# Joining the local and strided value products of attention in one slot, and turning the next rows earlier

### What is the reference?

```python
scores = scale * np.matmul(q, k.transpose(0, 1, 3, 2))
mask_local = (rel >= 0) & (rel < 32)
mask_strided = (rel >= 0) & (pos[None, :] % 32 == pos[:, None] % 32)
masks = [mask_local if h < 4 else mask_strided for h in range(8)]
scores = np.where(masks, scores, -1e9)
x = softmax(scores) @ v                       # (B, S, H * D)
xk = mu_k * x + (1 - mu_k) * x_prev           # x_prev: x one position earlier
xr = mu_r * x + (1 - mu_r) * x_prev
x = sigmoid(xr @ w_r) * (np.maximum(xk @ w_k, 0) ** 2 @ w_v)
h = np.maximum(x @ w_in, 0)
out = (h * sigmoid(conv3(h, conv_w))) @ w_out  # conv3: 3 taps along the positions, per channel
```

### Which lines change?

For the halves that joined() names, the local values move from slot 8 to slot 12, directly ahead of the strided ones on TensorE; the strided values go to the upper half of the same PSUM banks (from column 256), so that both blocks can stand there at once, and both copies out wait for the end of both blocks. In those passes mix_k of the local tiles moves from slot 10 to 13 and its low part from slot 12 to 15 (those of the strided tiles stay in slots 14 and 16), and the four turns of the next raw rows from slots 12, 14, 16, 18 to 6, 7, 10, 11.

```diff
--- before.py
+++ after.py
@@ -65,9 +65,12 @@
 
 
     PLAN = ((1, 2, 4, 8), (4, 5, 9, 12))
+    JOINED = ((1, 2, 4, 12), (4, 5, 9, 12))
     SECOND = ((2, 3, 5, 7), (5, 6, 9, 11))
     TURN = (1, 3)
-    MIX_LOCAL, MIX_STRIDED = 10, 14
+    MIX, MIX_JOINED = (10, 14), (13, 14)
+    LOW, LOW_JOINED = (12, 16), (15, 16)
+    TURNS, TURNS_JOINED = (12, 14, 16, 18), (6, 7, 10, 11)
 
     RING = 3
     GRING = 3
@@ -349,14 +352,25 @@
         def residues(tile):
             return min(THREE, STRIDE - THREE * tile)
 
+        def joined(h):
+
+            return 2 <= h < NH - 1
+
         def of_slot(h, step, slot):
-            return [i for i, at in enumerate(SECOND if h == 1 else PLAN) if at[step] == slot]
-
-        def strided_out(c, pairs, which):
+            plan = SECOND if h == 1 else JOINED if joined(h) else PLAN
+            return [i for i, at in enumerate(plan) if at[step] == slot]
+
+        def strided_column(h):
+
+            return BANK // 2 if joined(h) else 0
+
+        def strided_out(h, pairs, which):
 
             r0, r1 = (THREE * SET_S, STRIDE) if which else (0, THREE * SET_S)
             bank = values_bank(0, which)
-            src = ps[:, bank + pairs[0]:bank + pairs[-1] + 1, 0:JH * (r1 - r0)].rearrange("p a (r j) -> p a r j", j=JH)
+            c, x0 = h % 2, strided_column(h)
+            src = ps[:, bank + pairs[0]:bank + pairs[-1] + 1, x0:x0 + JH * (r1 - r0)]
+            src = src.rearrange("p a (r j) -> p a r j", j=JH)
             dst = xT[:, PAIRS + pairs[0]:PAIRS + pairs[-1] + 1, 1:1 + S].rearrange("p a (j r) -> p a r j", r=STRIDE)
             return src, dst[:, :, r0:r1, JH * c:JH * c + JH]
 
@@ -642,7 +656,7 @@
 
                 wait(pe, maxed, tiles_at(h + 1))
                 if n != block_at(0, 1):
-                    wait(pe, o_copied, n)
+                    wait(pe, o_copied, block_at(h) if joined(h) else n)
                 p = n % 2
                 if kind == LOC:
 
@@ -673,7 +687,7 @@
                             for tile in two:
                                 which, at = set_of(kind, tile)
                                 nq = JH * residues(tile)
-                                o0 = JH * THREE * at
+                                o0 = strided_column(h) + JH * THREE * at
                                 for hh in range(HG):
                                     pair, x = divmod(hh, 2)
                                     g = group_of(hh, which)
@@ -1049,7 +1063,7 @@
                     if slot >= 1:
                         mlp(h, slot - 1)
                     if h < NH - 1:
-                        for t0, at in ((0, MIX_LOCAL), (PAIRS, MIX_STRIDED)):
+                        for t0, at in zip((0, PAIRS), MIX_JOINED if joined(h + 1) else MIX):
                             if slot == at + 1:
                                 high_xk(h + 1, t0)
                                 high_xk(h + 1, t0 + 1)
@@ -1242,7 +1256,7 @@
             def copy_out(h, i):
                 n, c = block_at(h, i), h % 2
                 kind, first, tiles = blocks(h)[i]
-                wait(dve, o_done, n + 1)
+                wait(dve, o_done, block_at(h + 1) if joined(h) else n + 1)
                 for which in range(2):
                     t0, t1 = (split_of(kind), TILES_L if kind == LOC else TILES_S) if which else (0, split_of(kind))
                     if max(t0, first) >= min(t1, first + tiles):
@@ -1253,7 +1267,7 @@
                         src = ps[:, bank:bank + PAIRS, 0:Q * (t1 - t0)]
                         dst = xT[:, 0:PAIRS, x0:x0 + Q * (t1 - t0)]
                     else:
-                        src, dst = strided_out(c, range(PAIRS), which)
+                        src, dst = strided_out(h, range(PAIRS), which)
                     copied = nc.vector.tensor_copy(dst, src)
                 copied.then_inc(o_copied, 1)
 
@@ -1426,17 +1440,19 @@
                         dve.wait_ge(w1_loaded[i], 16)
                         nc.vector.tensor_copy(hi, raw_w).then_inc(w1_hi_dve, 1)
                     if ahead:
-                        for t0, at in ((0, MIX_LOCAL), (PAIRS, MIX_STRIDED)):
+                        for t0, at, low in zip((0, PAIRS), MIX_JOINED if joined(h + 1) else MIX,
+                                               LOW_JOINED if joined(h + 1) else LOW):
                             if slot == at:
                                 mix_k(h + 1, t0)
                                 mix_k(h + 1, t0 + 1)
-                            if slot == at + 2:
+                            if slot == low:
                                 low_xk(h + 1, t0)
                                 low_xk(h + 1, t0 + 1)
                     if slot in (14, 16, 18):
                         gate_v(h, (slot - 14) // 2)
-                    if h < NH - 2 and slot in (12, 14, 16, 18):
-                        turn(h + 2, h % 2, (slot - 12) // 2)
+                    turns = TURNS_JOINED if joined(h + 1) else TURNS
+                    if h < NH - 2 and slot in turns:
+                        turn(h + 2, h % 2, turns.index(slot))
                     if not ahead:
                         if 5 <= slot < 5 + len(PIECES):
                             k = slot - 5
```

### What did one profiled run look like?

How to read it: one execution, slowest core, us unless ns; L and a number is a source line. 1 busy time by engine, 2 the same in 40 slices (tenths; PEclk the granted TensorE clock), 3 DMA queues, 4 the chain that set the end, 5 groups by cost and what they waited for, 6 DMA issues and landing times.

```text
span 514.6 us, 15233 instructions
## 1 busy us (share of the span) xinstructions
PE 506.7 (98%) x6109; PEld 467.8 (91%) x6109; DVE 374.1 (73%) x895; ACT 313.7 (61%) x834; POOL 136.5 (27%) x170
## 2 busy tenths in 40 slices
PE   8899999999999999999999999999999999999997
PEld 6577999999999999999999999898998899889985
DVE  4769986775766667657575499699689918986990
ACT  3479379098197296295493484378378527855752
POOL 8029984262022361022372251600000000000000
PEclk9899999999999999999999999999999999999999
DMA  9983334354243253242213604122204020410003
GB/s 200 241 247 55 68 85 69 62 161 64 52 101 73 86 122 60 77 68 60 79 48 109 265 5 160 70 103 105 83 2 161 15 89 1 160 71 14 1 1 102
DMA packets 102171, 46.24 MB, mean 90 GB/s; under 512 B 91476, under 2 KB 91604, under 8 KB 102100
## 3 DMA queue, kind: packets, MB, share of 16 engines
q1 hardware_dynamic: 97150, 37.62, 28.4%
q0 software_dynamic: 2208, 6.98, 3.8%
q10 hardware_dynamic: 2742, 0.66, 0.8%
HBM read 32.26 MB, written 12.98 MB: 88 GB/s over the span
## 4 chain that ended last, share of the span: by engine, by line
PE 82%; DVE 10%; ACT 4%; issue 3%; DVEq 0%
PE ps L911 20%; PE ps L757 7%; PE ps L758 7%; PE ps L759 7%; PE ps L854 6%; PE ps L856 6%; PE ps L857 6%; PE ps L808 5%; PE ps L809 5%; PE ps L810 5%; PE ps L620 2%; PE ps L682 2%; ACT sm L946 2%; PE ps L743 1%; PE ps L663 1%
## 5 line engine op out<-in xcount | busy, mean ns | idle before, releaser
L550 POOL TENSOR_TENSOR k_lo<-k,k_hi 128x288 fp32r<-128x288 f32 x64 | 59.5, 938 | 118.7 <-ACT k_hi L969 118.7
L808 PE MATMUL ps<-k_hi,wb_hi 128*128 128x288 f32 x256 | 76.1, 297 | 0.0
L809 PE MATMUL ps<-k_lo,wb_hi 128*128 128x288 f32 x256 | 75.5, 295 | 0.0
L810 PE MATMUL ps<-k_hi,wb_lo 128*128 128x288 f32 x256 | 75.4, 295 | 0.0
L854 PE MATMUL ps<-x_hi,wi_hi 128*128 128x288 f32 x224 | 66.1, 295 | 1.1 <-DVE x2s L1325 1.0
L757 PE MATMUL ps<-xk_hi,wa_hi 128*128 128x288 f32 x224 | 67.0, 299 | 0.0
L856 PE MATMUL ps<-x_lo,wi_hi 128*128 128x288 f32 x224 | 66.3, 296 | 0.0
L758 PE MATMUL ps<-xk_lo,wa_hi 128*128 128x288 f32 x224 | 66.1, 295 | 0.0
L759 PE MATMUL ps<-xk_hi,wa_lo 128*128 128x288 f32 x224 | 66.0, 295 | 0.0
L911 PE MATMUL ps<-wb_hi,g_hi 128*128 128x512 f32 x144 | 56.9, 395 | 0.0
L911 PE MATMUL ps<-wb_lo,g_hi 128*128 128x512 f32 x144 | 56.9, 395 | 0.0
(11 more groups left out here) (130 smaller groups left out, 1265.7 us busy)
## 6 DMA issues: line engine op xcount, KB each, us to landing
x_raw<-x2d SPq DMA_DIRECT2D x12, 576.0 KB, 5.6
x2d<-xt POOLq DMA_DIRECT2D x8, 576.0 KB, 3.8
out_dram<-ob SPq DMA_DIRECT2D x16, 256.0 KB, 2.1
raw<-in_q_dram SPq DMA_DIRECT2D x96, 36.0 KB, 1.9
raw<-in_k_dram SPq DMA_DIRECT2D x96, 36.0 KB, 1.9
x2d<-x2s SPq DMA_DIRECT2D x4, 576.0 KB, 3.7
wk_raw<-in_moe_w_k_dram SPq DMA_DIRECT2D x4, 512.0 KB, 7.7
wv_raw<-in_moe_w_v_dram SPq DMA_DIRECT2D x4, 512.0 KB, 6.2
```

Source lines behind the costliest of these rows:

```text
L550: nc.gpsimd.tensor_tensor(k2_lo[:, m], k2[:, m % K2RING], k2_hi[:, m].bitcast(F32), ALU.subtract).then_inc(k2_done, 1)
L808: nc.tensor.matmul(dst, wb_hi[:, f, cols], k2_hi[:, f, :], start=(f == 0), stop=False)
L809: nc.tensor.matmul(dst, wb_hi[:, f, cols], k2_lo[:, f, :], start=False, stop=False)
L810: mm = nc.tensor.matmul(dst, wb_lo[:, f, cols], k2_hi[:, f, :], start=False, stop=(f == FT - 1))
```

### How fast was the old version?

| what | value |
|---|---|
| median of 3 runs (lowest, highest) | 517.0 us (515.27, 518.3) |
| profiled execution: its time, its span | 516.37 us, 514.6 us |
| granted TensorE clock, mean of the span | 0.997 of full speed |
| PE, DVE, ACT, POOL busy, share of the span | 98%, 73%, 61%, 27% |
| chain that ended last | PE 82%, DVE 10%, ACT 4%, issue 3% |
| pass over the second half, TensorE: local values, strided values, first matmul of the next pass | 80.66 us, 88.58 us, 102.40 us |
| raw rows (36 KB a transfer), issue to landing | 1.9 us, median |

### What happened to the run time?

Run time went up by 3.6%.

The changed kernel takes 535.7 us (median of 6 runs, 534.46 to 537.68) against 516.9 us for the kernel before (6 runs, 515.27 to 519.41). The ratio is 1.036, 95% interval 1.033 to 1.040. The profiled execution has a span of 532.6 us, 18.0 us more than before, at a mean granted TensorE clock of 0.983. PE is busy for 514.4 us (97%), DVE for 69%.

A forecast was written before the change was run, and what follows sets the result against it. TensorE was taken to bound the whole stretch. Joining -1.7 us, VectorE's waits +2.0 us and some tenths for missed waits made +0.7 us: 517.7 us, no measurable change, range 515.0 to 521.0 us.

The forecast's parts named there:

- a gain of 1.7 us for joining the runs: On TensorE, local run directly ahead of the strided one: one pair of edges less in each of five halves, about 1.7 us.
- a loss of about 2 us for VectorE's waits: Second half's pass: early turns wait for raw rows, VectorE ends near 105.6 us, xk needed at 103.6 us; about 2 us lost.
- The wait of 1.5 us forecast for slot 12: Second half's pass: VectorE turns the third half's strided probabilities late, so TensorE waits some 1.5 us in slot 12.
- the edges of a run: On TensorE, changes between large and small matmuls at a run's start and end; 0.35 us taken for a pair.
- the slower case: Strided rows land later still, two passes wait 3 us each, lower TensorE clock after idle time: 522 us; slower had chance 0.28.

### Why was the prediction wrong?

The prediction was 517.7 us with no measurable change, from a gain of 1.7 us for joining the runs and a loss of about 2 us for VectorE's waits. The kernel became 18.8 us slower, 535.7 us. **The main cause is the joined run on TensorE: up to 264 small matmuls in a row use up the instructions faster than they arrive. With TensorE's local values alone moved back to slot 8 the kernel took 520.6 us, with everything else of the change in place.** (The change moved the local values from slot 8 to slot 12, so that no large matmuls stand between them and the strided ones; a slot has 12 large matmuls.) Told by what was put back, and each kernel against the kernel before measured with it, the 18.8 us are some 11.3 us for the unbroken run (12 large matmuls put between its two parts: 7.5 us left; 9.0 us between the two spans), 5.5 us for the empty slot 8 (local values back there: 2.0 us left), and 2 us for the early turns (turns put back as well: nothing left that can be measured). Put back in the changed kernel itself, the turns gave some 4 us.

- **"VectorE's early turns wait for the raw rows and the pass over the second half loses about 2 us": right on VectorE, only in part on TensorE.** VectorE waited as forecast: its turn of the strided rows started at 95.48 us (forecast 95.4), and its last low part of xk ended at 105.1 us (forecast 105.6). The next pass began 1.8 us late, but only in part for this reason. TensorE stood 0.51 us for that piece of xk and 0.91 us for ScalarE. With the turns alone put back the pass was still 0.8 us longer than in the kernel before, so about 1.0 us of the 1.8 is theirs. The wait of 1.5 us forecast for slot 12 did not come. VectorE had turned the probabilities by 88.9 us, and the strided values, now behind the local ones, started at 89.64 us. With TensorE's local values back in slot 8 that wait was there, 0.77 us, and the whole kernel lost 0.41%, some 2 us. So the agreement of 1.8 with 2 is partly luck. What was missed besides is a second effect. VectorE came late into the third half's pass and passed this on to ScalarE, which made TensorE wait 1.74 us in slot 8 there, with the lower clock behind it; with the turns put back its wait in that pass was 1.05 us, without a fall of the clock.

- **"Joining takes the edges of a run away, 0.35 us in each of five passes": the failed step.** The saving was priced from the edges alone, and the run was taken to go on at its pace whatever its length. In the kernel before no run of small matmuls had more than 176, and a run of 88 takes 1.07 us, 12 ns a matmul. TensorE's instructions come in packets of 16 KB, one for about 127 matmuls, which at that pace last 1.5 us. In the changed kernel the packet alone needs 0.9 to 1.5 us, and TensorE went on only 1.2 to 1.6 us after the end of one. A run that held only one boundary between two blocks never stopped for more than 0.4 us. In the joined runs TensorE stopped for 1.48, 1.55 and 2.14 us in the passes over the third, fourth and fifth half. With 12 large matmuls put between the two runs, 0.7 us of these 5.2 us were left. With 64 tiny matmuls added at the start of the program, two of the stops moved by 64 matmuls, counted modulo the block of 127, the third went away, as its run then held only one boundary, and a run that had never stopped before stood for 1.31 us. With the turns alone put back they stayed at the same matmuls. The Trainium skill, "Runtime: NRT & Kernel Launch", section "Instruction fetch mechanics", says that instructions are fetched in blocks of 16 KB, 256 of them. The trace agrees: its packets hold 16 KB, and one comes for about 127 matmuls with their weight loads, 254 instructions. The Trainium skill says there too that the cost of crossing such a boundary is mostly hidden. The measurement decides: it is not hidden in these runs.

- **The price of the empty slot 8 was not in the sum at all.** The local run was counted as work that only changes its place. In slot 8 it also kept TensorE busy for 1.1 us while ScalarE, late with the exps of the strided block, caught up. Without it TensorE waited for a relu of ScalarE in all five passes, in slot 9 (in the third half's in slot 8), 4.2 us in total. How little there was to spare is to be seen in the kernel before. In the pass over the third half the relu behind the last exps, which frees the bank for slot 9, ends at 119.98 us, and slot 9 begins on TensorE at 120.28 us. The local run ahead of it takes some 1.3 us with its edges. With the local run at slot 11 the waits are 4.5 us, with it at slot 8 they are zero; with it at slot 8 and the turns put back, two of 2.0 us together stood in the second half's pass, in a kernel as fast as the one before. The 4.2 us alone are more than the gain that was forecast.

- **The clock was named only as a side of the slower case.** It falls from 2.4 to 1.2 GHz behind the stop of 1.74 us in slot 8 of the third half's pass, behind the one of 1.48 us in the strided values there, and during the one of 2.14 us in the fifth. This costs about 6 us (large matmuls start every 0.24 us instead of 0.13 for 13.6 us), somewhat more than the stops inside the runs. It did not fall behind the 1.55 us in the fourth. In the kernel with the runs apart it fell only behind the wait for ScalarE, and in the kernel with the local values in slot 8 nowhere in the passes.

- **The account.** Stops inside the runs 5.2 us, waits for ScalarE 4.2 us, for xk 0.5 us, clock about 6 us, together some 16 us of the 17.7 us by which the passes grew. The rest was not traced in full. A part of it is that a stop costs more than its idle time: from the last matmul ahead of the 1.48 us to the first behind it are 1.69 us. Against it stand the saved edges. They are 0.2 us a pass, not 0.35: in the pass over the third half, before, the last large matmul starts at 117.29 us and the second one behind the run at 118.82 us, 1.53 us, of which two are at the pace of large ones (0.27 us). In the joined run the local part takes 1.06 us.

- **The range and the slower case.** The slower case was put at 522 us, by later raw rows. The raw rows landed as forecast, and the time came from elsewhere. So it was not a wide tail of the forecast mechanism but another mechanism that the sum did not contain.

The length of a run does not decide alone, and the traces show what does. Block boundaries can be counted in steps of 127 matmuls from the stops, to within a few matmuls. In all nine stops of over 1.3 us (three each in the changed kernel, with the turns alone put back, and with 64 matmuls added) the run held the boundary ahead of the stop too, and the packet started only 0.4 to 1.4 us after TensorE had passed it. From that boundary to the restart it took 2.8 to 4.0 us. Where the earlier boundary was among the first seven matmuls of a run, the packet had started 0.6 to 1.3 us ahead of it, and TensorE did not stop, or for 0.39 us at most. The kernel before has such a run, the 176 strided matmuls of the fifth half's pass: boundaries at 199.01 and 200.27 us, packet from 197.70 to 198.84 us. It got away with nothing to spare, as the second boundary came 1.43 us after the packet's end. So did the joined run of 176 in the second half's pass of the changed kernel (packet's end 88.60 us, boundary 90.07 us). The one in the sixth half's pass held only one boundary.

What stays open is what starts the fetch of a block, and so why a packet starts ahead of a boundary that follows large matmuls and behind one in the middle of small ones.

### What carries over to other kernels?

Before short matmuls are put into one run, compare the run's length with the instruction packets in the trace: if a block's worth of matmuls is done faster than a packet arrives, TensorE stops, and it may then go on at half the clock. Keep such a run below one block, so that no two boundaries can lie in it, and put some large matmuls ahead of the next: 12 of them left 0.7 us of 5.2 us here. And before work is moved out of a slot of the engine that sets the end, ask which engine was catching up there: a run in the middle of a dense stretch can be slack for another.

### What did the runs show of the hardware?

- TensorE's instructions arrive in packets of 16 KB, one for about 127 matmuls with their weight loads. In the nine stops of over 1.3 us that three kernels show inside their strided values, TensorE went on 1.2 to 1.6 us after the end of the packet (for instance packet's end 132.38 us, next matmul 133.63 us). In the profile such a stop is idle time with the releaser "issue".
- In the changed kernel the granted clock fell to 1.2 GHz behind stops of 1.74 and 1.48 us and during one of 2.14 us, in a stretch that was otherwise dense. With the turns put back it fell behind stops of 1.88 and 2.21 us and during one of 1.94 us. Behind the stop of 1.48 us the large matmuls ran at 0.44 us from 135.86 us on, 2.2 us after the restart. A stop of 1.55 us had no such fall.
- Where a stop falls depends on how many instructions stand ahead of it in the whole program: 64 tiny matmuls at the start moved it by 64 matmuls, counted modulo the 127 of a block.
- A block of about 127 small matmuls was passed in 1.26 us without a stop when its packet had started 1.31 us ahead of the block's first matmul (kernel before, fifth half's pass). When the packet started 0.75 us behind it, the stop was 1.48 us (changed kernel, third half's pass).
